# Attention and two mixture layers: layer 1 routed chunk by chunk into slot tables

## What was changed

The routing of layer 1 is taken out of its own stage. After each chunk VectorE picks the experts of its four tiles, TensorE counts them, and each token's entry (row, gate, token) is stored by an indirect DMA into a table in memory with a region for every expert. After the fourth chunk the expert with the most tokens so far is picked; its first two blocks come from the first 16 tiles alone, and its weights are loaded and split in the last chunk. The numbers of blocks and loads come later, from `tables()`. Each block's entries are read from memory (`read_slots`), ahead of its gather. The last tiles' work stands between the first blocks' products. The chunk loops are unrolled, and the two weight slots lie interleaved. Layer 2 is routed as before.

```diff
+            def count_chunk(k):
+                pe.wait_ge(chunk_onehot, k + 1)
+                wait(pe, x_placed, k)
+                pe.matmul(ps[:, COUNT_BANK, 0:E * B], ones_r[:], a_oh[:], start=True, stop=True)
+                pe.matmul(ps[:, COUNT_BANK, E * B:2 * E * B], from_r[:], a_oh[:], start=True, stop=True)\
+                  .then_inc(chunk_counted, 1)
...
+            for c in range(C):
                 for b in range(B):
                     tile(c, b)
+                    if c > 0 and b == 2:
+                        count_chunk(c - 1)
...
+                if m == 0:
+                    pe.wait_ge(state_ready, NT - B)
+                    turn_in(0)
+                    turn_x(C - 1, B - 2)
+                    route_x(C - 1, B - 2)
+                    carry_in(C - 1, B - 1)
+                    attend(C - 1, B - 1)
+                    first_product(0, {1: [last_tile], 3: [last_count]})
+                    turn_in(1)
+                    pe.wait_ge(x_placed, C)
+                    pe.wait_ge(x_ready, NT)
+                    step(0)
...
+            last_qkv(0)
+            last_qkv(1)
+            sp.wait_ge(first_known, 1)
+            chosen = sp.value_load(t_first[0:1, 0:1], min_val=0, max_val=E - 1)
+            load_first(chosen, 0)
+            load_first(chosen, 1)
+            last_qkv(2)
+            load_first(chosen, 2)
+            last_qkv(3)
+            for ch in range(3, NCH):
+                load_first(chosen, ch)
...
+            def read_slots(j):
+                wait(act, meta_in, j * 16)
+                known = isinstance(j, int) and j < 2
+                act.wait_ge(first_known if known else rows_known, 1)
+                row = act.value_load((t_row0 if known else t_row)[0:1, at(j)], min_val=0, max_val=E * REGION)
+                act.dma_start(meta[:, at(j)].rearrange("p a n -> p (a n)"), slots[bass.ds(row, P)]).then_inc(meta_in, 16)
...
+                if m == 0:
+                    read_slots(1)
+                    split_x(0)
+                    keep_x(C - 1, B - 2)
+                    keep_xT(C - 1, B - 1)
+                    first_part(NCH - 2)
+                    keep_x(C - 1, B - 1)
+                    chunk_exp(C - 1)
+                    first_part(NCH - 1)
+                    relu(0)
+                    split_x(1)
+                    act.wait_ge(late_slots, (NT - EARLY) * 16)
+                    read_slots(2)
+                    read_slots(3)
+                    step(0)
...
+            def place_x(k, tiles):
+                pool.wait_ge(x_placed, k + 1)
+                for b in tiles:
+                    t = k * B + b
+                    pool.sem_inc(dma_turn, 1)
+                    pool.indirect_dma_start(slots, bass.IndirectOffsetOnAxis(ap=slot_idx[:, t:t + 1], axis=0),
+                                            entries[:, t], None, bounds_check=slot_bound, oob_is_err=False)\
+                        .then_inc(early_slots if k <= PICK else late_slots, 16)
...
+                if c > 0:
+                    place_x(c - 1, range(B))
...
+                    gather(0)
+                    decay_q(C - 1, 3)
+                    place_x(C - 2, range(B))
+                    rest_x(0)
+                    gather(1)
+                    place_x(C - 1, range(2))
+                    rest_x(1)
+                    place_x(C - 1, range(2, B))
+                    rest_h(0)
+                    for s in x_out:
                         pool.wait_ge(s, NT // 2 * 16)
+                    gather(2)
+                    rest_x(2)
+                    gather(3)
+                    pool.wait_ge(blocks_known, 1)
...
+            def choose(k):
+                dve.wait_ge(lg_added, (k + 1) * B)
+                link(v.tensor_reduce(a_max[:], lg1[:], AXX, ALU.max))
+                top_l = a_max[:].unsqueeze(2).broadcast_to(of_chunk)
+                link(v.tensor_tensor(a_cand[:], lg1[:], top_l, ALU.is_equal))
+                v.tensor_tensor(a_d[:], lg1[:], top_l, ALU.subtract).then_inc(chunk_shifted, 1)
+                link(v.tensor_tensor(a_cand[:], a_cand[:], fix("rev").unsqueeze(1).broadcast_to(of_chunk), ALU.mult))
+                link(v.tensor_reduce(a_top[:], a_cand[:], AXX, ALU.max))
+                v.tensor_tensor(chunk_e(a_oh[:]), a_cand[:], a_top[:].unsqueeze(2).broadcast_to(of_chunk),
+                                ALU.is_equal).then_inc(chunk_onehot, 1)
+
+            def place(k):
+                tiles = slice(k * B, k * B + B)
+                dve.wait_ge(chunk_exps, k + 1)
...
+                link(v.tensor_reduce(a_sum[:], a_ex[:], AXX, ALU.add))
+                dve.wait_ge(chunk_counted, k + 1)
+                link(v.tensor_tensor_scan(a_inc[:], fix("scan0"), ps[:, COUNT_BANK, 0:E * B], 0.0, ALU.mult, ALU.add),
+                     v.tensor_scalar(a_sum[:], a_sum[:], 1e-9, None, ALU.add))
...
+                link(v.tensor_reduce(a_max[:], a_cand[:], AXX, ALU.add))
+                v.tensor_copy(slot_idx[:, tiles], a_max[:]).then_inc(x_placed, 1)
+                dve.wait_ge(x_placed, k + 1)
...
+            for c in range(C):
                 for b in range(B):
                     tile(c, b)
+                    if c == 0 and b == 1:
+                        prepare()
+                    if c > 0 and b == 1:
+                        choose(c - 1)
+                    if c > 0 and b == 2:
+                        place(c - 1)
+                        if c - 1 == PICK:
+                            choose_first()
+                    if c == C - 1:
+                        for ch in FIRST_PARTS[b]:
+                            rest_first(ch)
             add_bias(C - 1, B - 2)
+            rest_first(NCH - 2)
             add_bias(C - 1, B - 1)
+            choose(C - 1)
+            place(C - 1)
+            rest_first(NCH - 1)
...
-            route(0, NT)
+            tables()
```

More of the change, by code:

```diff
@@ L65, in program @@
         x_rows = nc.dram_tensor("x_rows", (NT * P, DM), F32, kind="Internal").ap()
+        slots = nc.dram_tensor("slots", (E * REGION + P, ENTRY), I32, kind="Internal").ap()
         y_rows = nc.dram_tensor("y_rows", (NT * P, DM), F32, kind="Internal").ap()
@@ L99, in program @@
         r_blk = sb("r_blk", [P, NB, NBE], F32)
+        flat = r_blk[:].rearrange("p a n -> p (a n)")
+        f_in = flat[:, 0:NB * E].rearrange("p (t e) -> p t e", e=E)
+        f_by = flat[:, NB * E:3 * NB * E].rearrange("p (s t e) -> p s t e", e=E, t=NB)
         slot_val = sb("slot_val", [P, 3, NBE], F32)
         gate_of = sb("gate_of", [P, 2, NB], F32)
-        tok_idx = sb("tok_idx", [P, 2, NB + PAD], I32)
+        tok_idx = sb("tok_idx", [P, NB + PAD], I32)
+        xT = sb("xT", [P, 2, DM], F32)
+        lg1 = sb("lg1", [P, B, E], F32)
+        a_max = sb("a_max", [P, B], F32)
+        a_top = sb("a_top", [P, B], F32)
+        a_sum = sb("a_sum", [P, B], F32)
+        a_d = sb("a_d", [P, B, E], F32)
+        a_ex = sb("a_ex", [P, B, E], F32)
+        a_cand = sb("a_cand", [P, B, E], F32)
+        a_oh = sb("a_oh", [P, E * B], F32R)
+        a_inc = sb("a_inc", [P, E * B], F32)
+        a_pos = sb("a_pos", [P, E * B], F32)
+        a_base = sb("a_base", [P, E], F32)
+        slot_idx = sb("slot_idx", [P, NT], I32)
+        entries = sb("entries", [P, NT, ENTRY], I32)
+        f_cnt = sb("f_cnt", [P, E], F32)
+        f_cand = sb("f_cand", [P, E], F32)
+        f_one = sb("f_one", [P, 1], F32)
+        f_first = sb("f_first", [P, E], F32)
+        f_other = sb("f_other", [P, E], F32)
+        f_nb = sb("f_nb", [P, E], F32)
+        f_n = sb("f_n", [P, E + 1], F32)
+        f_u = sb("f_u", [P, E + 1], F32)
+        f_ce = sb("f_ce", [P, E + 1], F32)
+        f_r = sb("f_r", [P, E + 1], F32)
+        f_base = sb("f_base", [P, E], F32)
+        f_end = sb("f_end", [P, E], F32)
+        f_rank = sb("f_rank", [P, E], F32)
+        f_row = sb("f_row", [P, E], F32)
+        f_of = sb("f_of", [1, 3, NB], F32)
+        meta = sb("meta", [P, NB + PAD + 1, ENTRY], I32)
+        t_row = sb("t_row", [1, NB + PAD + 1], I32)
+        t_row0 = sb("t_row0", [1, 2], I32)
+        t_first = sb("t_first", [1, 1], I32)
         gather_idx = sb("gather_idx", [P, 1], I32)
@@ L138, in stacked @@
             return place
-        in_block = stacked(block_at, lo_at)
+        in_block = stacked(block_at, w_at)
         h_sb = in_block("h_sb", [P, FF])
@@ L198, in program @@
         x_out = [sem(f"x_out{i}") for i in range(2)]
+        slots_empty = sem("slots_empty")
+        empty_out = sem("empty_out")
+        early_slots = sem("early_slots")
+        late_slots = sem("late_slots")
+        entries_fixed = sem("entries_fixed")
+        rows_known = sem("rows_known")
+        meta_in = sem("meta_in")
+        x_placed = sem("x_placed")
+        chunk_shifted = sem("chunk_shifted")
+        chunk_exps = sem("chunk_exps")
+        chunk_onehot = sem("chunk_onehot")
+        chunk_counted = sem("chunk_counted")
+        first_known = sem("first_known")
```

(106 more changed lines are left out.)

359 lines of the change are left out of this document (214 added, 145 removed).

## What the kernel has to compute

```python
def _attn_ref(q, k, v):                      # B, H, S, D = 4, 8, 768, 64
    for t in range(S):
        state = gamma * state + outer(k[:, :, t], v[:, :, t])
        y[:, :, t] = scale * einsum('bhd,bhde->bhe', q[:, :, t], state)

def _moe_ref(x, modality_id, w_gate, modality_bias, w1, w2):   # N, D, E, F = 3072, 512, 8, 1024
    logits = x @ w_gate + modality_bias[modality_id]
    e_idx = argmax(logits, axis=1)
    gate_w = softmax(logits)[arange(N), e_idx]
    for e in range(E):
        mask = e_idx == e
        out[mask] = gate_w[mask, None] * (relu(x[mask] @ w1[e]) @ w2[e])

# _moe2_ref is the same without the bias, and with the row times
# sigmoid(x @ w_output_gate)[row, e_idx]; reference() is _moe2_ref(_moe_ref(attention)).
```

## The kernel as it stood

| | us |
|---|---|
| median of 3 runs (lowest to highest) | 938.95 (938.17 to 940.67) |
| the profiled execution | 936.35 |
| its span | 934.5 |
| TensorE busy | 881.5 (94%) |
| VectorE / ScalarE / GpSimd busy | 326.0 / 310.4 / 453.2 |

### Profiler output for the unedited kernel

One profiled execution on the slowest core, in us unless ns is written; L12 is line 12 of the kernel. 1 busy time (PEld: TensorE's weight loads), 2 busy tenths in 40 slices (PEclk: granted clock), 3 DMA queues, 4 the chain that ended last, 5 costly groups with the idle time before them and its releaser, 6 DMA issues. The chain is left out here.

```text
span 934.5 us, 18720 instructions
## 1 busy us (share of the span) xinstructions
PE 881.5 (94%) x5277; PEld 726.4 (78%) x5278; DVE 326.0 (35%) x445; ACT 310.4 (33%) x548; POOL 453.2 (48%) x438
## 2 busy tenths in 40 slices
PE   7999985999999999999999678999999999999993
PEld 4999963788888888888888546888888888888882
DVE  4777548900000034000003685055400385343400
ACT  1222212243434434334343203333333333333331
POOL 5333305444444455534445434466545666655653
PEclk9999986899999999999999778999999999999997
DMA  8777615621101134110103305145410355342200
GB/s 313 265 267 255 220 46 219 224 87 45 34 34 45 36 118 121 45 34 34 45 20 112 99 19 195 39 146 170 154 42 28 126 174 162 113 138 77 74 29 22
DMA packets 29250, 103.37 MB, mean 111 GB/s; under 512 B 5242, under 2 KB 5402, under 8 KB 26672
## 3 DMA queue, kind: packets, MB, share of 16 engines
q1 hardware_dynamic: 16416, 71.51, 23.6%
q0 software_dynamic: 9216, 25.26, 8.0%
q10 hardware_dynamic: 3600, 6.36, 1.8%
HBM read 87.38 MB, written 20.45 MB: 115 GB/s over the span
## 5 line engine op out<-in xcount | busy, mean ns | idle before, releaser
L1050 DVE CAST w_hi<-stage 128x1024 f32 (+1 forms) x84 | 75.3, 897 | 486.3 <-PE ps L456 414.0
L480 PE MATMUL ps<-w_hi,h_hi 128*128 x432 | 176.0, 407 | 5.5 <-POOL h_lo L739 5.5
L480 PE MATMUL ps<-w_hi,h_lo 128*128 x432 | 171.9, 398 | 0.0
L480 PE MATMUL ps<-w_lo,h_hi 128*128 x432 | 171.7, 398 | 0.0
L732 POOL TENSOR_TENSOR x_lo<-x_full,x_hi 128x512 fp32r<-128x512 f32 x58 | 77.3, 1333 | 188.7 <-ACT x_full L605 188.6
L456 PE MATMUL ps<-w_hi,x_hi 128*128 x432 | 142.7, 411 | 2.6 <-ACT x_hi L604 1.7
L1052 DVE TENSOR_TENSOR w_lo<-stage,w_hi 128x1024 f32 (+1 forms) x88 | 137.9, 1570 | 11.1 <-DVE w_hi L1050 1.7
L456 PE MATMUL ps<-w_hi,x_lo 128*128 x432 | 138.4, 401 | 2.5 <-POOL x_lo L732 2.5
L739 POOL TENSOR_TENSOR h_lo<-h_full,h_hi 128x512 fp32r<-128x512 f32 x108 | 137.8, 1303 | 1.1
L456 PE MATMUL ps<-w_lo,x_hi 128*128 x432 | 138.2, 401 | 0.0
L609 ACT ACTIVATE h_sb<-ps 128x1024 f32<-128x1024 f32 x54 | 55.4, 1026 | 214.5 <-PE ps L456 214.5
(11 more groups left out here) (147 smaller groups left out, 974.4 us busy)
## 6 DMA issues: line engine op xcount, KB each, us to landing
stage<-weights SPq DMA_DIRECT2D x88, 512.0 KB, 3.9
qkv_sb<-qkv SPq DMA_DIRECT2D x20, 1024.0 KB, 5.4
x_rows<-x_sb ACTq DMA_DIRECT2D x24, 256.0 KB, 3.3
qkv_sb<-qkv SPq DMA_DIRECT2D x4, 768.0 KB, 4.2
decay_sb<-decay SPq DMA_DIRECT2D x1, 774.0 KB, 8.8
xg<-y_rows,gather_idx POOLq DMA_INDIRECT x31, 3.5
xg<-x_rows,gather_idx POOLq DMA_INDIRECT x29, 3.4
out<-y_sb,scatter_idx POOLq DMA_INDIRECT x28, 2.8
```

The lines of the kernel that those rows point to most:

```text
L480: mm = pe.matmul(ps[:, O_BANK], h[:, f * P:(f + 1) * P], w[:, bass.ds(off + (KD * FF + f * DM), DM)], start=(f == 0 and first), stop=(f == ...
L1050: v.tensor_copy(w_hi[:, cols], raw).then_inc(whi_ready, 1)
```

## Timing with the edit

The kernel now needs 1.4% more time.

The changed kernel takes 951.93 us (median of 4 runs, 951.26 to 952.62) against 939.01 us for the kernel before: 12.9 us longer, a ratio of 1.0135 with a 95% interval of 1.011 to 1.0161. It was forecast 23 us faster.

The account below looks back on a forecast made before the run. TensorE bounds the kernel almost throughout, except in layer 1's routing, where some 36 of 45.1 us are waiting. 36 less 13 (5 vector operations, 2 stores, 6 third block) saves 23 us: 916 us, range 905 to 928.

Parts of the forecast that it names:

- what bounds the kernel: Whole kernel: TensorE bounds it almost throughout, except in layer 1's routing between attention and the free run of the products.
- about 36 us: Layer 1's routing, between attention and the free products: of 45.1 us some 36 are waiting, which the change moves under attention.
- The step that failed first: Attention: some 15 short chained VectorE operations a chunk, 4.5 us, mostly fit; 5 us lost over six chunks, counts' matmuls included.
- The second step: Handover to the blocks: the third block's slots, table, slot read and gather cost 6 us of waiting; 23 us remain saved.
- 2 for the stores: GpSimd: 24 indirect stores at about 1.3 us, before the next decayed queries and the second block's rest, cost 2 us.
- the bad case: Operations and stores delay every chunk by 5 us, third block's 15 us wait drops the clock: about 945 us; slower 0.05.

## Looking back

### Why the prediction was wrong

- **The main cause.** The change moved layer 1's routing under attention, but put it into the in-order queues of GpSimd, VectorE and ScalarE at places where TensorE then waits, and most of the longer waits are followed by some microseconds at half its clock. With the stores of the slot table spread one to a tile the kernel took 942.79 us instead of 951.93, with the handover's slot reads moved on ScalarE 943.19, with two groups of operations moved on VectorE 948.69, and with all three 930.11, against 939.01 and 938.41 us for the kernel before in the two sets of runs. The same work in another order is 0.9% faster than the kernel before; as ordered it is 1.35% slower. The amount of work was not the loss.

- **Right: what bounds the kernel, and where there was time to win.** The forecast said that TensorE bounds it and that about 36 us between attention and the free run of the products were waiting. Most of that could be won: from the last chunk's first attention output to the second block's first products it was 60.9 us before and is 35.8 after, 25.1 less. The loss lies in attention and behind that point. Layer 2's counting starts 12.1 us later than before, close to the 11.6 us that were already lost at the third block. That layer 2 itself would not move is not shown (403.4 us from its counting to the end, 399.3 before, in single executions that differ by such amounts).

- **The step that failed first: that most of the vector operations fit, and attention loses 5 us.** Attention lost 20.3 us up to the last chunk's first output (134.36 us against 114.09). The forecast weighed the added work against each engine's idle time, and by that measure it was right: VectorE's added operations take 3.0 us in a middle chunk (4.5 were forecast), and with all three edits the same mark is at 114.14 us. It did not follow the order. Per middle chunk, four stores in a row (5.5 us in all) delayed GpSimd, two of its multiplies for decayed queries then ran back to back for 2.51 us, and VectorE's decay of the running state (state_d), 0.69 us alone, took 2.65 us beside them, with TensorE behind it. Spread, the stores left state_d at 0.69 us and a middle chunk at 20.19 us instead of 23.53 (19.90 before the change). The rest was the same kind: some 0.3 us of added operations at the start let GpSimd's multiply go ahead of VectorE's decayed keys (kd_sb, 1.63 us instead of 0.69) and TensorE waited 2.97 us instead of 1.70, and the pick of the first expert, 2.2 us in one piece, made it wait 1.99 us in the fifth chunk.

  The Trainium skill, "SBUF — State Buffer", section "Who interferes with whom", says that a VectorE instruction with two inputs in SBUF contends with a GpSimd instruction that reads SBUF, that the lock on the shared ports is exclusive, and that the order of issue decides which of the two blocks. The trace agrees: state_d beside a GpSimd multiply takes 0.69 us when it starts first (the multiply then 1.7 to 1.8 us instead of 1.25), and 2.65 us when two multiplies are ahead of it.

- **The second step: that the third block costs 6 us, and the rest of the 36 comes back.** From the last chunk's first output to the third block's hidden values the handover won 8.7 us; with 6 us for the third block and 2 for the stores taken off the 36, it should have won 28. This step and the one before make 34.6 of the 35.9 us between forecast and measurement. The third block's chain was sized well: 4.72 us of waiting once the waits ahead of it were gone, 6.4 with all edits. Two waits were not seen. The first block's gather came 5.1 us late: the 2 KB read of its slots stood late in ScalarE's queue, at 141.09 us, and took 4.4 us to land (median of these reads 1.7) while weights were being loaded; issued at 135.4 us it took as long, and the wait was 0.20 us. And the high part of the first block's hidden values (h_hi) came 5.8 us late, because ScalarE stood in the reads for the third to fifth block, which need the table of blocks, before it split those values; with the reads behind the split this wait was gone.

- **The term that was missing: TensorE's clock after each wait.** The forecast counted waits at their length and kept the clock for the bad case. With dummy matmuls filling the waits, and none of their causes taken away, the kernel took 942.27 us: 9.7 us less (8.4 if each kernel is set against its own runs of the kernel before). That is what the low level cost on balance: up to the last chunk's first output 10.8 us came back, and a longer wait for the third block's gather, 4.14 us instead of 0.84, took part of it again. In the changed kernel a 1.69 us wait is followed by matmuls of 2.01 and 1.82 us instead of 1.14 and 1.09, 1.6 us lost again, and 148 to 154 us, in and behind the 5.1 us wait, shows a granted clock of 0.50, 1.2 GHz of 2.4. By an estimate from the starts of such rows, waits of 1.69 to 5.8 us cost 1.6 to 3.5 us more behind them where the clock fell. It does not always fall: behind the same 2.97 us wait of the first chunk the clock was 0.66 for ten microseconds in the changed kernel and 1.00 in the run with only the handover's reads moved. What decides it was not tested.

- **The bad case that was named** (operations and stores hold up every chunk by 5 us, then a wait of 15 us for the third block drops the clock: 945 us) was half right, with a chance that was much too small (slower: 0.05). Each of the five steps from a chunk to the next did lose 3.1 to 6.6 us, by the order and not by the amount. The third block's wait was 0.84 us; the first block's gather and h_hi were waited for in its place. That the time came near 945 us is in part luck.

- **What stays open.** Even with all three edits the saving is 8.3 us, not 23. The last chunk has a wait of 5.0 us for its queries, behind weight parts; with the queries first, TensorE waited 4.97 us for VectorE, which stood behind the first weight part, and the kernel took 932.2 us. No other order was run, and a pick that leaves more time for the load was not tried.

### What to carry to other kernels

Work moved under a busy stage is not paid by its amount but by its place in each in-order queue: ask for every added instruction what stands behind it, who waits for that, and which of two engines on a shared way gets there first. Spread added work over the tiles instead of doing a chunk's share in one piece, and put a read that needs late data behind the work that does not. Where the bound is TensorE, reckon with some microseconds of low clock behind a new wait (1.6 to 3.5 here, where the clock fell) or keep the engine busy in it, and look at matmuls in a window and at the granted clock, not at the busy share.

### What the hardware showed that was not expected

- A delay of 0.3 us was enough to turn round who goes first: kd_sb started at 19.84 us before (0.69 us long, GpSimd's multiply starting at 19.99), and at 20.14 after the change, 0.18 us behind the multiply, and took 1.63 us. TensorE's next scores started 1.24 us later for it, and the fourth tile's output 3.4 us later.
- A small operation can be long, too: a scan of nine elements in `tables()` took 1.95 us from 168.19, where a scan of the same shape just ahead of it took 0.18. GpSimd computed x_lo, the low part of a block's rows, from 168.81 to 170.10, and the scan ended 0.04 us later; every trace of the changed kernel and its variants shows the pair so. That x_lo holds it is likely but not shown, as the scan began before x_lo and no run has it without.
- The same wait can drop TensorE's clock in one execution and not in another: behind one and the same 2.97 us wait it was 0.66 and 1.00. The busy share does not tell: TensorE was busy in all of 82 to 100 us before and after the change, and did 238 matmuls at a granted clock of 1.00 and 218 at 0.91.
